# Moving rows between partitions directly, in place of a write to memory and a read back, in a Fourier mixer kernel

## The edit

The last two groups of `y` (slots 40 to 43 and 44 to 46, 28 waves of the batch's second half) no longer pass through `y_spill`. For each wave there is one transfer from 32 partitions of `y` to one partition of `v`: 16 for group 10 and 12 for group 11, 32 KB each. The spill of the first pair of units stays between the two groups. TensorE's wait for `v_in[1]` covers these transfers and the six transfers of earlier groups into that half of `v`, and it now stands ahead of `up1(0)` and `up1(1)`, since the transfers are also what reads `y` last.

```diff
--- before.py
+++ after.py
@@ -460,12 +460,22 @@
                         sp.dma_start(v[FREQS:FREQS + 1, b, 0:N2, :],
                                      y_spill[lo * ROWS + N2:(lo + 1) * ROWS, :].rearrange("(w r) d -> w r d", w=1)).then_inc(v_in[b], 16)
 
+            def move_v(q):
+                sp.wait_ge(v_ready, copied(q) + pieces(q))
+                sp.wait_ge(v_extra, min(q + 1, LASTQ))
+                for e in range(slots(q)):
+                    for r in range(UP):
+                        at = (4 * q + e) * UP + r - FREQS
+                        sp.dma_start(v[at:at + 1, 1, :, :], y[r * ROWS:(r + 1) * ROWS, 4 * q + e, :]).then_inc(v_in[1], 16)
+
             for j in range(BR_CH):
                 load_w1(j)
             for q in range(LASTQ):
-                write_v(q)
                 if q < LASTQ - 1:
+                    write_v(q)
                     read_v(q)
+                else:
+                    move_v(q)
                 if q == 7:
                     sp.wait_ge(ab_ready, MID + 1)
                     for j in range(BR_CH, IT_CH):
@@ -478,9 +488,7 @@
                 sp.dma_start(x_spill[:, :, at:at + SPILL], xs[x_slot(pair)][:, :, :]).then_inc(spilled[x_slot(pair)], 16)
 
             spill(0)
-            write_v(LASTQ)
-            read_v(LASTQ - 1)
-            read_v(LASTQ)
+            move_v(LASTQ)
             for j in range(IT_CH, NWCH):
                 load_w1(j)
 
@@ -849,10 +857,10 @@
             for i in range(4, GROUPS):
                 unit_idft1(i)
             for n in range(2):
-                pe.wait_ge(v_out[n], 16 * (QUADS // 2))
+                pe.wait_ge(v_out[n], 16 * ((LASTQ - 1) // 2))
+            pe.wait_ge(v_in[1], 16 * (6 + (slots(LASTQ - 1) + slots(LASTQ)) * UP))
             up1(0)
             up1(1)
-            pe.wait_ge(v_in[1], 16 * 8)
             for i in range(GROUPS, UNITS):
                 unit_idft1(i)
```

## What the kernel has to compute

```python
def mixer(x, w_r, w_i, b_r, b_i):                 # x: (2, 3008, 256)
    X = np.fft.rfft(x, axis=1)
    Xr, Xi = (X.real.astype(np.float32), X.imag.astype(np.float32))
    Yr = Xr @ w_r - Xi @ w_i + b_r
    Yi = Xr @ w_i + Xi @ w_r + b_i
    Yr = np.sign(Yr) * np.maximum(np.abs(Yr) - 0.01, 0.0)
    Yi = np.sign(Yi) * np.maximum(np.abs(Yi) - 0.01, 0.0)
    return np.fft.irfft(Yr + 1j * Yi, n=3008, axis=1)

def moe(x, w_in, w_out):                          # 6016 x 256, FF = 2048
    h = x @ w_in
    return (h * np.cos(h)) @ w_out

def moe2(x, w_in, w_out):
    h = x @ w_in
    return (h * np.clip(h + 3.0, 0.0, 6.0) / 6.0) @ w_out

out = moe2(moe(mixer(x)))
```

## Where the time went without the edit

| | us |
|---|---|
| time, median of 3 executions | 1135.17 (1134.95 to 1135.27) |
| the profiled execution: time / span | 1133.22 / 1131.4 |
| TensorE busy (matmul) | 1123.2 (99% of the span) |
| ScalarE / VectorE / GpSimd busy | 821.9 / 785.0 / 748.9 |
| chain that ended last | TensorE 97%, DMA 2% |

### Its profile

How to read it: one execution, slowest core, us unless ns; L and a number is a source line. 1 busy time by engine, 2 the same in 40 slices (tenths; PEclk the granted TensorE clock), 3 DMA queues, 4 the chain that set the end, 5 groups by cost and what they waited for, 6 DMA issues and landing times.

```text
span 1131.4 us, 18123 instructions
## 1 busy us (share of the span) xinstructions
PE 1123.2 (99%) x6302; PEld 943.3 (83%) x6302; DVE 785.0 (69%) x1113; ACT 821.9 (73%) x1403; POOL 748.9 (66%) x625
## 2 busy tenths in 40 slices
PE   9999999999999999999999999999999999999998
PEld 9877899888888888888888888888888888888898
DVE  7667647788888888888888877755555555555544
ACT  3333457879888888889898988677677677677664
POOL 0445358868868668668678999857558458557454
PEclk9999999999999999999999999999999999999999
DMA  9476983010020020010121310100200200200100
GB/s 364 166 132 133 178 248 130 15 56 1 1 75 1 1 75 1 26 51 1 38 75 38 94 56 1 53 22 0 75 1 1 75 1 1 70 1 1 38 1 33
DMA packets 33090, 65.91 MB, mean 58 GB/s; under 512 B 2716, under 2 KB 14236, under 8 KB 32682
## 3 DMA queue, kind: packets, MB, share of 16 engines
q1 hardware_dynamic: 32856, 64.63, 19.1%
q10 hardware_dynamic: 144, 0.12, 0.1%
HBM read 40.10 MB, written 24.64 MB: 57 GB/s over the span
## 4 chain that ended last, share of the span: by engine, by line
PE 97%; DMA 2%; SPq 0%; ACT 0%; issue 0%; DVE 0%
PE banks L769 42%; PE banks L747 37%; PE banks L725 3%; PE banks L705 3%; PE banks L576 2%; PE banks L615 2%; PE banks L616 2%; PE banks L622 2%; PE banks L676 2%; PE banks L641 2%; DMA v<-y_spill 1%; DMA y_spill<-y 1%; PE banks L658 1%; DMA xb<-in_x 1%; PE banks L738 0%; SPq L424 0%
## 5 line engine op out<-in xcount | busy, mean ns | idle before, releaser
L1618 POOL TENSOR_TENSOR gb_lo<-gb,gbh 128x512 fp32r<-128x512 f32 (+1 forms) x352 | 466.7, 1336 | 262.6 <-ACT gbh L1121 259.9
L769 PE MATMUL banks<-gb_lo,w1h 128*128 128x512 f32 (+1 forms) x704 | 272.4, 387 | 0.0
L769 PE MATMUL banks<-gbh,w_lo 128*128 128x512 f32 (+1 forms) x704 | 272.4, 387 | 0.0
L769 PE MATMUL banks<-gbh,w1h 128*128 128x512 f32 (+1 forms) x704 | 272.4, 387 | 0.0
L1121 ACT ACTIVATE gbh<-gb 128x512 fp32r<-128x512 f32 (+1 forms) x352 | 218.8, 621 | 72.3 <-DVE gb L1366 59.1
L1366 DVE SCALAR_TENSOR_TENSOR gb<-gb,banks 128x512 f32<-128x512 f32 (+1 forms) x144 | 97.0, 674 | 134.9 <-ACT gb L1114 134.9
L769 PEld LDWEIGHTS banks<-gb_lo,w1h 128*128 128x128 f32 x704 | 132.2, 188 | 26.0
L769 PEld LDWEIGHTS banks<-gbh,w1h 128*128 128x128 f32 x704 | 132.2, 188 | 25.9
L769 PEld LDWEIGHTS banks<-gbh,w_lo 128*128 128x128 f32 x704 | 132.2, 188 | 25.7
L1108 ACT ACTIVATE gb<-gb,half_pi 128x512 f32<-128x512 f32 x160 | 115.2, 720 | 33.7 <-DVE gb L1353 33.0
L747 PE MATMUL banks<-th,sh 128*128 128x512 f32 (+1 forms) x352 | 136.5, 388 | 0.0
(11 more groups left out here) (120 smaller groups left out, 1964.6 us busy)
## 6 DMA issues: line engine op xcount, KB each, us to landing
t<-x_spill SPq DMA_DIRECT2D x20, 512.0 KB, 4.7
w<-in_w_ff SPq DMA_DIRECT2D x32, 256.0 KB, 5.9
xb<-in_x SPq DMA_DIRECT2D x14, 512.0 KB, 11.4
x_spill<-xs SPq DMA_DIRECT2D x16, 376.0 KB, 7.1
y_spill<-y SPq DMA_DIRECT2D x11, 512.0 KB, 4.2
v<-y_spill SPq DMA_DIRECT2D x10, 512.0 KB
x_spill<-yt SPq DMA_DIRECT2D x10, 512.0 KB, 3.9
out_y<-yt SPq DMA_DIRECT2D x10, 512.0 KB, 3.1
```

What stands on the lines that cost most here:

```text
L769: mm = pe.matmul(bank[:, y_bank(tile) + c, 0:w], wt[:, at:at + P], a[:, 0:w], start=(p == 0 and e == 0 and n == 0), stop=(p == PAIRS - 1 a ...
L1618: pool.tensor_tensor(gbl[n % RING_G][:, 0:w], gb[n % RING_G][:, 0:w], gbh[n % RING_H][:, 0:w].bitcast(fp32), ALU.subtract).then_inc(b_gl, 1)
```

## A guess before measuring

TensorE, busy for 99% of the span, was taken to bound the kernel. Losing 0.7 us ahead of the up products and winning 0.90 us behind them summed to -0.2 us: 1135.0 us, between 1133.8 and 1139.5 us.

## Timing with the edit

Slower: a run takes 1.5% more time than it did.

The changed kernel takes 1153.22 us (median of 4, 1152.85 to 1154.6) against 1135.06 us before: 18.2 us more, a ratio of 1.0146 with a 95% interval of 1.0103 to 1.019. The forecast was 1135.0 us with a range up to 1139.5 us.

What follows compares the result with a forecast made beforehand.

Steps and rivals of the forecast that it cites:

- The issues: On the one queue: 28 issues at 0.36 us each with a gap of 0.07 us, the last 12 ending at 144.2 us.
- The landing: After the last issue: 2.5 us to land, below a whole write's 4.2 us since only 32 KB move, giving 146.7 us.
- strongest other side: Rival on the queue: 0.6 us per transfer, last landing about 151.5 us, TensorE waits 5.5 us, 1139.8 us; slower had chance 0.26.
- took 3.07 us to issue: Sign on the queue before the change: two reads taken to hint that transfers into one partition are slow or hold it.
- The place of the wait: Ahead of the first up products: TensorE needs the data at 145.96 us, not 151.24 us, and loses 0.7 us there.
- the 1.17 us for VectorE: TensorE's idle time before the first up products, for VectorE's last sum of the first half: claimed to stay.
- the later spills and weight loads: Behind the transfers on the queue: start 1 to 2 us later, with less traffic beside them; nothing on TensorE waited for them.

## Afterwards

### Why the prediction was wrong

**The main cause of the outcome** is that the 28 direct transfers, which replace the last two writes and reads, complete `v` at 164.82 us in place of 151.24 us, 13.6 us later, on TensorE's path. With the order of the transfers changed so that two behind each other go to partitions four apart, the data landed 22.6 us after the first issue in place of 32.1 us, and the kernel took 1144.74 us. So 8.5 to 9.5 us come from the order, in which each transfer goes to the neighbour of the partition ahead of it; on another chip, with the wait behind the up products, the same change of order gave 6.7 us and let the second half's units start 9.5 us sooner. The swap also changed the order in which the partitions of `y` are read, so it is likely, and not shown, that the way into `v` is the narrow place.

The way through memory, which the change removed, filled 16 and then 12 partitions of `v` at one time, in one packet of 32 KB for each (3.0 to 5.2 us, by the trace's records of packets), and needed 19.8 us from the issue of the second last write (131.42 us) to the last landing. The direct way filled one partition at a time, in 32 packets of 1 KB over 16 engines.

The Trainium skill ("SBUF — State Buffer", Door 1: The DMA port swizzle) gives four neighbouring partitions one port and about 27 GB/s to each port; by that rule the old order kept all engines at one port for up to four transfers, and the new one moved on with every transfer. The runs agree in kind: a distance of four took the mean packet from 237 to 95 ns. They do not confirm the figure: 896 KB went at 32 GB/s from the first of their packets (136.5 us) to the landing, and the queue moved 52 GB/s between 153.5 and 156.5 us. No run here measured a single port alone.

**The issues**: the prediction took 0.43 us for each transfer, from the 0.36 us of a write; it was 0.63 us (0.59 and a gap of 0.04), so 28 of them take 17.6 and not 12.0 us, 5.6 us more. With the neighbours apart this is nearly all that is left: the last issue starts 19.8 us after the first, of which 17.7 us are 27 issues and the spill between them, and the landing follows 2.85 us behind. Why such an issue takes 0.59 us, where a read of v from memory takes 0.30 us, stayed open. Seven transfers of 128 KB in place of 28 of 32 KB began their last issue 12.7 us sooner and still landed at 159.04 us, so fewer issues alone would not have saved the change.

**The landing** is the step that failed most: the prediction let the data land 2.5 us behind the last issue, by bytes alone, since a transfer moves only 32 KB, and let the queue never stand. They landed 7.9 us behind its end (8.51 us behind its start), after three issues had stood for 1.8 to 3.2 us. The data came 18.1 us later than the 146.7 us forecast: 1.4 us by the later first issue, 5.6 us by the pace of the issues, 5.4 us by the three that stood and 5.4 us by the landing, with a small rest in gaps. A transfer's time was read from its size, and the 28 were taken to run beside each other, whatever partitions they write. With the neighbours apart no issue stood for more than 1.22 us, and the landing took 2.85 us from its start. Of the 8.51 us some 4 lie behind the start of the last 1 KB packet (160.78 us); what they went to was not found.

The prediction's strongest other side was that an issue takes 0.6 us, with data at 151.5 us and 1139.8 us. The pace came true (0.63 us), but by luck: it was drawn from two reads into v that "took 3.07 us to issue". That row spans two issues and the wait between them. The second one, read alone, started when the write ahead of it had landed (141.42 us):

```profile
141.44 0.31 SPq L457 DMA_DIRECT2D v<-y_spill  x1
```

Each of the two took 0.3 us, so the trace before held no sign of slow issues there. The standing issues, the long landing and the clock were missing in this case too.

**The place of the wait**: the prediction saw that the wait now stands ahead of the first two up products and priced it at the lateness of the data alone. That is right in form, but with the data this late the products follow them in full: 6.8 us of the loss, of which 4.35 us are their length and 2.4 us the clock. With the wait moved ahead and nothing else, the kernel with its way through memory took 1141.84 us, 6.7 us more than without, its clock's part included.

**The clock** had no term at all. After 18.59 us of idle time TensorE ran at first at 1.2 GHz, and the up products took 6.78 us in place of 4.35 us. It could have been worse: with the wait put back behind the products the clock stayed at half through all 128 passes of the units, 27.66 us in place of 14.45 us, and the kernel took 1161.38 us, beside 1153.76 us for the change as it is. So the place of the wait, which looks like a cost, spared 7.6 us once the data were late. These passes do not keep the clock down every time: in the run with the neighbours apart the same passes of the first half ran at half clock and then at the full one (the granted clock is the third number from the end of a line):

```profile
135.20:137.70 2.50, 2.50 (x13) 2.50 (x13) 0.07 (x1) 0.49 (x1) 0.02 (x1) 0.50 0.09 13
137.90:146.00 8.10, 8.10 (x73) 7.96 (x72) 4.86 (x13) 4.94 (x11) 5.87 (x11) 1.00 0.52 61
```

What decides between the two stays open.

**What was right**: TensorE bounds the kernel, at most about 1 us could be won, the 1.17 us for VectorE hide in the wait, and the later spills and weight loads cost nothing: from the start of the second half's units to the end both kernels take 980 us. In sum: data 13.6 us later and 6.8 us of products behind them give the 20.4 us by which the profiled spans differ (20.3 us), and the medians differ by 18.2 us.

### What to carry to other kernels

Price a transfer by the partitions that it writes at one time, and by the one its successor writes, before its bytes: here a way through memory that fills 16 partitions at once, in pieces of 32 KB, beat a direct way that fills one after the other, in pieces of 1 KB (which of the two differences counts was not tried apart). Many small transfers on one queue have their issue time as a floor (here 28 x 0.63 us), and it belongs in the sum before the gain. When a change can make TensorE idle, add the price of its clock: here what ran first afterwards went with 2.4 us in one case and 13 us in the other, so a wait is not always best moved behind the work that doesn't need it. And a timeline row of several instructions spans the waits between them: before a long one is taken for slow work, look at its instructions one by one.

### What the runs showed of the hardware

- Packets of 1 KB took 56 ns on average (median 46) when written to memory in the kernel before. From partition to partition they took 237 ns on average (median 152) when all engines wrote to one partition and then to its neighbour, and 95 ns (median 69) when the next transfer went four partitions on.
- A read back into v moved a partition's 32 KB as one packet, 16 or 12 at a time, of 3.0 to 5.2 us each for the last 28.
- A transfer from 32 partitions to one took 0.59 us to issue, a read of 16 rows from memory 0.30 us, a write of 512 pieces 0.37 us: the issue time did not follow the number of pieces.
- Transfers from 128 partitions to four were carried by four engines each, by their completion packets, and those to one partition (32 pieces) by 16.
- After idle times of 13.51 us and of 2.63 us the granted clock was 0.50 and 0.53 while the 128 unit passes ran (27.66 and 26.45 us in place of 14.45 us), though TensorE was busy all that time; after 18.59 us it came back within the 6.78 us of the 384 wide up products. In another run it came back while such unit passes ran (0.50 from 135.2 to 137.7 us, 1.00 from 137.9 us).
